# Attention and two MLPs: everything in the transposed domain, heads in pairs, attention of later batches interleaved with MLP units

**Profiler page.** One profiled execution on the slowest core, in us unless ns is written; L12 is line 12 of the kernel. 1 busy time (PEld: TensorE's weight loads), 2 busy tenths in 40 slices (PEclk: granted clock), 3 DMA queues, 4 the chain that ended last, 5 costly groups with the idle time before them and its releaser, 6 DMA issues.

```text
span 1794.6 us, 29017 instructions
## 1 busy us (share of the span) xinstructions
PE 1766.4 (98%) x10272; PEld 1655.9 (92%) x10272; DVE 913.4 (51%) x1595; ACT 706.3 (39%) x1268; POOL 202.1 (11%) x201
## 2 busy tenths in 40 slices
PE   6999999999999999999999999999999999999998
PEld 5999999899999999999999999999999999999997
DVE  7999999743344444444444444444433433343332
ACT  5777777522333323332333233323222322232221
POOL 6666666000000000000000000000000000000000
PEclk9999999999999999999999999999999999999999
DMA  2222224233333233333333333332433333333320
GB/s 73 69 69 72 68 71 139 87 106 116 113 106 103 93 111 101 106 106 106 105 108 100 102 100 106 106 106 89 138 121 106 97 131 121 106 99 128 121 88 31
DMA packets 205744, 180.41 MB, mean 101 GB/s; under 512 B 12497, under 2 KB 179281, under 8 KB 205649
## 3 DMA queue, kind: packets, MB, share of 16 engines
q1 hardware_dynamic: 203280, 173.51, 30.3%
q10 hardware_dynamic: 2368, 5.51, 0.8%
HBM read 173.48 MB, written 5.51 MB: 100 GB/s over the span
## 4 chain that ended last, share of the span: by engine, by line
PE 80%; DVE 0%; issue 0%; ACT 0%
PE h_ps L733 39%; PE y_ps L750 38%; PE h_ps L680 1%; PE h_ps L669 1%; PE h_ps L698 1%; PE h_ps L706 0%; PE y_ps L658 0%; DVE in_nat L891 0%; ACT in_hi L786 0%; DVE in_lo L854 0%; DVE in_lo L851 0%; DVE y_t L927 0%
## 5 line engine op out<-in xcount | busy, mean ns | idle before, releaser
L844 DVE TENSOR_TENSOR w_lo<-w_raw,w_hi 128x768 fp32r<-128x768 f32 x190 | 182.0, 958 | 674.0 <-ACT w_hi L782 674.0
L750 PE MATMUL y_ps<-h_hi,w_hi 128*128 128x448 f32 x1152 | 424.4, 368 | 0.0
L733 PE MATMUL h_ps<-in_hi,w_hi 128*128 128x448 f32 x1152 | 415.9, 361 | 3.1 <-DVE in_lo L851 1.1
L733 PE MATMUL h_ps<-in_hi,w_lo 128*128 128x448 f32 x1152 | 417.9, 363 | 0.0
L750 PE MATMUL y_ps<-h_hi,w_lo 128*128 128x448 f32 x1152 | 417.8, 363 | 0.0
L750 PE MATMUL y_ps<-h_lo,w_hi 128*128 128x448 f32 x1152 | 417.7, 363 | 0.0
L733 PE MATMUL h_ps<-in_lo,w_hi 128*128 128x448 f32 x1152 | 417.4, 362 | 0.0
L781 ACT ACTIVATE w_hi<-w_raw 128x768 fp32r<-128x768 f32 x189 | 159.7, 845 | 538.1 <-PE y_ps L750 538.1
L817 ACT ACTIVATE h_hi<-h_ps 128x448 fp32r<-128x448 f32 x192 | 104.7, 545 | 380.1 <-PE h_ps L733 338.5
L733 PEld LDWEIGHTS h_ps<-in_hi,w_hi 128*128 128x128 f32 x1152 | 215.6, 187 | 19.1 <-DVE in_lo L851 1.5
L733 PEld LDWEIGHTS h_ps<-in_lo,w_hi 128*128 128x128 f32 x1152 | 216.2, 188 | 15.8
(11 more groups left out here) (90 smaller groups left out, 1407.3 us busy)
## 6 DMA issues: line engine op xcount, KB each, us to landing
w_raw<-in_moe_w_ch SPq DMA_DIRECT2D x384, 384.0 KB, 3.8
qk_raw<-in_q SPq DMA_DIRECT2D x48, 112.0 KB, 2.0
qk_raw<-in_k SPq DMA_DIRECT2D x48, 112.0 KB, 2.1
qt_raw<-in_q_t SPq DMA_DIRECT2D x48, 112.0 KB, 2.5
v_nat<-in_v SPq DMA_DIRECT2D x48, 112.0 KB, 2.0
out<-o_nat ACTq DMA_DIRECT2D x12, 336.0 KB, 5.0
out<-in_nat ACTq DMA_DIRECT2D x4, 336.0 KB, 3.1
u_sb<-in_moe_U SPq DMA_DIRECT2D x4, 56.0 KB, 2.5
```

The costliest lines, as they stand in the source:

```text
L733: last = nc.tensor.matmul(h_ps[j % 2][:, :S], w[:, j % NW, c, :], x[:, c, :], start=(c == 0 and t == 0), stop=(c == DC - 1 and t == 2))
L750: last = nc.tensor.matmul(y_ps[c][:, :S], w[:, j % NW, c * P:(c + 1) * P], x[:, j % 2, :], start=(j == 0 and t == 0), stop=(j == FC - 1 an ...
L844: nc.vector.tensor_tensor(w1_lo[:, r], w1_raw[:, r], w1_hi[:, r].bitcast(F32), ALU.subtract)
```

**Timings so far.**

- time, median of 3 runs (lowest, highest): 1796.31 us (1793.86, 1797.29)
- span of the profiled execution: 1794.6 us, 29017 instructions
- PE busy: 1766.4 us (98%), 10272 matmuls
- DVE busy: 913.4 us (51%)
- ACT busy: 706.3 us (39%)
- POOL busy: 202.1 us (11%)
- HBM read, written: 173.48 MB, 5.51 MB

**Task.**

```python
# q, k, v: (4, 12, 448, 64) f32;  moe_w_ch1, moe2_w_ch1: (768, 3072);  moe_w_ch2, moe2_w_ch2: (3072, 768)
def rmsnorm(x, g):
    rms = np.sqrt(np.mean(x * x, axis=-1, keepdims=True) + 1e-06)
    return x / rms * g
q_n, k_n = rmsnorm(q, g_q), rmsnorm(k, g_k)
scores = (1.0 / np.sqrt(64)) * np.matmul(q_n, k_n.transpose(0, 1, 3, 2))
attn = np.exp(scores - np.max(scores, axis=-1, keepdims=True))
attn = attn / (np.sum(attn, axis=-1, keepdims=True) + 1e-09)
x = np.matmul(attn, v).transpose(0, 2, 1, 3).reshape(4, 448, 768)

mu = np.mean(x, axis=-1, keepdims=True)
var = np.mean((x - mu) ** 2, axis=-1, keepdims=True)
xn = (x - mu) / np.sqrt(var + 1e-06) * g_ln
x = x + np.maximum(xn @ w_ch1, 0.0) @ w_ch2            # first MLP

h = x.transpose(0, 2, 1) @ U @ V                       # U (448, 32), V (32, 448)
u = x + h.transpose(0, 2, 1)
out = u + np.maximum(u @ w2_ch1, 0.0) @ w2_ch2         # second MLP
```

**Change tried.** The kernel is rewritten. Activations lie with the channels on partitions from the attention's output to the stored result, and the host turns the output back. The host also lays out q, k and v by pairs of heads and the weights by units of 128 by 768.

- Attention takes two heads at a time, in eight steps per pair. Scores are six matmuls with 64 rows each per block of 112 queries: three terms for each of the two heads, the heads on rows 0 to 63 and 64 to 127. Exponentials are divided by their sum on GpSimd before they are turned. The value product has V as weights and 448 columns of turned exponentials moving: fp32 for the six pairs of batch 0, two single-pass matmuls (high and low part of the exponentials, with V's high and low part side by side in the weights) for the others.
- The first 72 steps (`ALONE`) run by themselves. After them, each step is followed by one MLP unit of 18 matmuls. A unit is one of six hidden blocks or one of six output blocks; four groups of twelve units make a stage. The output of a unit is added to `x_t` by VectorE at once, so that no PSUM bank is held over a stage.
- The 48 transposes per stage between layouts fall away. The layer norm takes its sums over channels with a matmul by a constant, and its squares on ScalarE and GpSimd. For the low-rank mix, 24 transposes per batch (`natural`) remain; its products are as before.

```diff
-                def score(pair, n, i):
...
-                    nc.tensor.matmul(scores[i][:TP, :S], lhs, k_hi[:, slot, :], start=True, stop=False)
-                    nc.tensor.matmul(scores[i][:TP, :S], lhs, k_lo[:, slot, :], start=False,
-                                     stop=True).then_inc(scores_done, 1)
...
-                    for c in range(NI):
-                        last = nc.tensor.matmul(av_ps[:TP, m * D:(m + 1) * D], e_t[:, m, c, :], v_nat[:, slot, c, :],
-                                                start=(c == 0), stop=(c == NI - 1))
...
-            def build_item(s, c):
...
-            def back_item(f, n, bank):
...
+    PER = 8
+    TURN_LAG = VALUE_LAG = 2
+    WHOLE = PB
+    STEPS = PER * (NP_ + 1) + TURN_LAG + VALUE_LAG + 2
+    ALONE = PER * (PB + 3)
+    NR = 3
+    NB = 3
+    NE = 3
...
+        def score_of(n):
+            t, i = divmod(n, PER)
+            return (t, i // 2) if 0 <= t < NP_ and i % 2 == 0 else None
+        def turn_of(n):
+            t, i = divmod(n - PER - TURN_LAG, PER)
+            return (t, i // NI, i % NI) if 0 <= t < NP_ else None
+        def value_of(n):
+            return turn_of(n - VALUE_LAG)
...
+        def score_bank(t, i):
+            return m_ps[:TP, 0:2, :S] if score_alone(t, i) and i % 2 == 0 else s_ps[:TP, :, :S]
+        def value_bank(t, h):
+            return m_ps[:, 2, :S] if value_alone(t, h) and h == 1 else av_ps[:, :S]
...
+        LN_MEAN, LN_SQUARE, LN_VAR, LN_RSTD, LN_IN = 37, 38, 42, 43, 44
+        XS, ZED, MIX_OUT, U_IN = 4, 14, 18, 42
...
+        def walk(start, step, unit):
+            start()
+            for k in range(-ALONE, K):
+                if k + ALONE < STEPS:
+                    step(k + ALONE)
+                unit(k)
...
 @block.gpsimd
...
+                def squares(t):
+                    pool.wait_ge(nat_in[t % 2], 16 * (t // 2 + 1))
+                    if t:
+                        pool.wait_ge(ss_done, t)
+                        pool.wait_ge(khi_done, t)
+                    raw = nat[:, t % 2, 0:2].rearrange("p a h i d -> p (a h i d)")
+                    nc.gpsimd.tensor_tensor(qk_sq[:].rearrange("p a h i d -> p (a h i d)"), raw, raw,
+                                            ALU.mult).then_inc(sq_done, 1)
+                def root(t):
+                    pool.wait_ge(ms_done, t + 1)
+                    if t >= 2:
+                        pool.wait_ge(exp_done, PER * (t - 1))
+                    nc.gpsimd.tensor_tensor(rs[:, t % 2].rearrange("p a h i -> p (a h i)"), qk_ms[:],
+                                            m_half[:TP], ALU.pow).then_inc(rs_done, 1)
+                def normalise(t, i):
+                    pool.wait_ge(rinv_done, NI * t + i + 1)
+                    for h in range(2):
+                        e = e_nat[:, t % 2, h, i, :]
+                        nc.gpsimd.tensor_scalar(e, e, rinv[:, t % 2, h, i:i + 1], 1.0, ALU.mult,
+                                                ALU.mult).then_inc(nrm_done, 1)
+                def add_up(t):
+                    b, c = divmod(t, PB)
+                    if c == 0:
+                        return
+                    if c == 1:
+                        wait(pool, xn_done, DC * b)
+                    pool.wait_ge(xout_done, 2 * t + 2)
+                    if c > 1:
+                        pool.wait_ge(xsum_done, (PB - 1) * b + c - 1)
+                    nc.gpsimd.tensor_tensor(xsum[:], x_t[:, b, 0, :] if c == 1 else xsum[:], x_t[:, b, c, :],
+                                            ALU.add).then_inc(xsum_done, 1)
...
 @block.tensor
...
+                def score(t, i):
+                    if i == 0:
+                        emptied(pe, "k", t)
+                        pe.wait_ge(qlo_done, t + 1)
+                    m = NI * t + i
+                    wait(pe, exp_done, 2 * (m - 1 if score_alone(t, i) else m))
+                    to = score_bank(t, i)
+                    for a, b in ((q_hi, k_hi), (q_hi, k_lo), (q_lo, k_hi)):
+                        for h in range(2):
+                            rows = slice(h * D, (h + 1) * D)
+                            last = nc.tensor.matmul(to[:, h], a[rows, t % 2, i * TP:(i + 1) * TP], b[rows],
+                                                    start=a is q_hi and b is k_hi, stop=a is q_lo)
+                    last.then_inc(s_done, 1)
+                def turn_e(t, h, c):
+                    if c == 0:
+                        pe.wait_ge(nrm_done, PER * t + PER - 1 + h)
+                    to = bank("e", t, h, c)
+                    for i in range(NI):
+                        last = nc.tensor.transpose(to[:TP, i * TP:(i + 1) * TP], e_nat[:, t % 2, h, i, c * TP:(c + 1) * TP],
+                                                   ident[:TP, :TP])
+                    last.then_inc(te_done, 1)
+                def value(t, h, c):
+                    j = PER * t + NI * h + c
+                    if h == 0 and c == 0:
+                        if whole(t):
+                            pe.wait_ge(v_in[t % 2], 16 * (t // 2 + 1))
+                        else:
+                            pe.wait_ge(vst_done, t - WHOLE + 1)
+                    if c == 0:
+                        wait(pe, xout_done, 2 * t + h - 1 if value_alone(t, h) else 2 * t + h)
+                    emptied(pe, "e", t, h, c)
+                    if whole(t):
+                        nc.tensor.matmul(value_bank(t, h)[h * D:(h + 1) * D], v_whole(t)[:, h, c],
+                                         e_all[:, j % NE], start=c == 0, stop=c == NI - 1
+                                         ).then_inc(vc_done, 1)
+                        return
+                    for e in (et_hi, et_lo):
+                        last = nc.tensor.matmul(value_bank(t, h), v_st[:, t % 2, h, c, :], e[:, j % NE, :],
+                                                start=c == 0 and e is et_hi, stop=c == NI - 1 and e is et_lo)
+                    last.then_inc(vc_done, 1)
+                def mean(b):
+                    pe.wait_ge(xsum_done, (PB - 1) * (b + 1))
+                    nc.tensor.matmul(bank("mean", b)[:, :S], mean_w[:], xsum[:], start=True, stop=True).then_inc(te_done, 1)
+                def natural(b, n):
+                    i, half = divmod(n, 2)
+                    if n == 0:
+                        pe.wait_ge(m_free, UN * (b + 1))
+                    to = bank("nat", b, n)
+                    for c in range(DC // 2):
+                        last = nc.tensor.transpose(to[:TP, c * P:(c + 1) * P],
+                                                   x_t[:, b, half * (DC // 2) + c, i * TP:(i + 1) * TP], ident[:])
+                    last.then_inc(te_done, 1)
+                def step(n):
+                    if (at := turn_of(n)):
+                        turn_e(*at)
+                    if (at := score_of(n)):
+                        score(*at)
+                    if (at := prep_of(n)) and at[1] == TURN_K:
+                        turn_k(at[0])
+                    if (at := value_of(n)):
+                        value(*at)
+                def unit(k):
+                    b, r = ln_for(k)
+                    if b is not None:
+                        if r == LN_MEAN:
+                            mean(b)
+                        if r == LN_VAR:
+                            variance(b)
+                        if r == LN_RSTD:
+                            spread(b)
+                    b, r = mix_for(k)
+                    if b is not None:
+                        if XS <= r < XS + 2 * NI:
+                            natural(b, r - XS)
+                        if r in (ZED, ZED + 1):
+                            low_rank(b, r - ZED)
+                        if MIX_OUT <= r < MIX_OUT + DC:
+                            mixed(b, r - MIX_OUT)
+                    if k < 0:
+                        return
+                    s, r, g, a = kind(k)
+                    pe.wait_ge(wlo_done, k + 1)
+                    wait(pe, m_free, k - NB + 1)
+                    if k == 0:
+                        pe.wait_ge(exp_done, 2 * (FIRST + 1))
+                    if k == 2:
+                        pe.wait_ge(xout_done, FIRST_AV + 1)
+                    to = m_ps[:, k % NB]
+                    hidden = is_hidden(k)
+                    x_hi, x_lo = (in_hi, in_lo) if hidden else (h_hi, h_lo)
+                    for c in range(DC):
+                        if hidden and r == 0:
+                            pe.wait_ge(inlo_done, DC * s + c + 1)
+                        if not hidden and a == DC and c >= DC - 2:
+                            pe.wait_ge(m_free, k - DC + c + 1)
+                        for n, (a_w, x) in enumerate(((w_hi, x_hi), (w_hi, x_lo), (w_lo, x_hi))):
+                            last = nc.tensor.matmul(to[:, :S], a_w[:, k % NR, c * P:(c + 1) * P], x[:, c, :],
+                                                    start=c == 0 and n == 0, stop=c == DC - 1 and n == 2)
```

(212 more changed lines are left out.)

1119 lines of the change are left out of this document (412 added, 707 removed).

**Predicted.** TensorE was taken to bound both halves of the kernel before. The terms 13 + 144 + 12 + 1,369 + 168 + 9 + 16 + 12 summed to 1,743 us; the forecast was 1,742 us, between 1,705 and 1,780.

**Outcome.** The edit cost 1.6% of the run time.

The changed kernel takes 1827.02 us, the median of four runs (1821.6 to 1828.35), beside 1796.8 us for the kernel before on the same chip (1793.86 to 1798.7). The ratio is 1.0161, with a 95% interval of 1.0143 to 1.0178: slower by 30 us, where 1,742 us had been forecast.

The account below looks back on a forecast made before the run.

Parts of the forecast that it names:

- The price of a big matmul: Whole kernel: 6,912 big matmuls at 0.198 us each, 1,369 us before and after.
- The stall that was set aside: Interleaved stretch: TensorE's in-order queues stall 0.6 us at each of 120 steps, 72 us, giving 1,815 us; slower overall had 0.07.
- 11.2 us a pair: Interleaved stretch: transposes 2.8, score matmuls 4.8, value matmuls 3.2, K's transposes 0.4 us; fifteen pairs make 168 us.
- 13 us up to the first scores: Start of the kernel: 13 us pass before the first score.
- nine slots of 16 us: First nine pairs of heads, run alone: 16 us each with waits between engines, 144 us in all.
- 12 us for the first layer norm: Before the first MLP matmul: the first layer norm's chain, which nothing hides well, adds about 12 us.
- 15.5 us a pair: Stretch alone: GpSimd's squares, power, K's norm, normalisations and running sum take about 15.5 us, sharing the limit.
- 2.4 us a pair: Attention: if the two heads' score matmuls on separate rows overlap, up to this is won, giving near 1,710 us.
- the 9 + 16 + 12 of the sum: Outside attention: remaining layout transposes 9 us, low-rank mix 16, later layer norms, stage changes and the end some 12.

**Why the prediction was wrong.**

**The outcome in short.** 1,742 us were forecast and 1827.02 us measured, 30 us more than the kernel before. The change does save TensorE work in attention and in the layout transposes, but three things took back more:

- The first 72 steps of attention, which run alone up to the first MLP matmul, take 184.3 us. The kernel before would need about 147 us for that much: 344.6 us less fifteen pairs at 13.2 us.
- The weight loads stood behind the attention loads on SyncE and stalled the interleaved stretch. With the attention loads issued by ScalarE, and nothing else changed, the time fell by 24 us.
- The buffers came to lie in SBUF so that every big matmul takes 0.2027 us in place of 0.2000, 19 us in all. With the activations shifted by 64 bytes alone the time fell by 18 us.

With both edits together the kernel took 1784.03 us, 0.7% less than the kernel before (1797.21 us). So the last two causes are shown by runs. The first is the largest part of the loss, and no run removed it.

**The price of a big matmul.** The prediction counted 202 matmuls in 40 us, took 0.198 us each, and carried 1,369 us unchanged from before to after. The count was too coarse, since the distance is 0.2000 us; this gives 14 us, which belong to both kernels. And "unchanged" was false: the same instructions on the same shapes took 0.2027 us, 6,912 x 0.0027 = 19 us. A padding of 64 bytes before the activations of the changed kernel brought 0.2000 us back and won 18 us. A padding of 192 bytes in the kernel before brought 0.2027 us about and cost 18.5 us. In both slow kernels the activations leave 128 on division of their address by 256, in both fast ones 192; the weights leave 128 in all four. Nothing in the diff shows this: it is where the allocator put things. Whether the position relative to the weights counts, or the activations' own, these runs do not tell apart, nor whether the pattern repeats every 256 bytes or every 128 (the remainders by 128 are 0 and 64).

**The stall that was set aside.** For the interleaved stretch the sum had only the work of TensorE, 11.2 us a pair and 168 us in all, and nothing for waits. The prediction named stalls there as the way to a slower kernel, 0.6 us at every step, and put them at nothing without a reason. The work itself was right: by the undisturbed distances a pair costs 10.7 us, 166 us for the 124 units. But the stretch cost 202.6 us beyond its big matmuls, because of a stall at every eighth step. SyncE issues both the weights (384 KB for every unit) and a pair's 896 KB, and in front of the latter it waits until GpSimd has split V: 13 times, up to 16.5 us, 209.6 us in all. No weight load behind can be issued meanwhile, and the three weight slots run empty. ScalarE then waits for weights for 80 us in all, and the exponentials behind that are late for the next pair's scores. With the pair loads issued by ScalarE these 80 us were gone, the stretch cost 176.5 us, and the time fell by 24 us. Some 10 us beyond the 166 stay, and no run traced them.

Two things delay the weights there, the wait in front of the issue and the pair's bytes in front of theirs. No run changed one of them alone, but the trace weighs them: around 216 us SyncE issued nothing for 16.6 us, and the weights issued just behind the pair's loads landed after 5.9 us where the median is 3.0. The Trainium skill, in "DMA: Bandwidth & Descriptors", section "Issuing engines are not separate DMA queues", says that DMAs of different issuing engines interleave on the same 16 DMA engines, and that issuing from several saves only the sequencer's time to start a DMA, usually small beside the DMA itself. The bytes here were the same and the gain was 24 us: by this weighing the time won lies mostly in front of the issue, in a wait that held up the loads behind it, and not in starting a DMA.

**The stretch alone.** 13 us up to the first scores, nine slots of 16 us, one for each pair of heads, and 12 us for the first layer norm had been forecast, 169 us, and it took 184.3. Up to 124 us all went as forecast (13 + 7 x 16 = 125), but by luck, for another reason than given. GpSimd, held to need 15.5 us a pair, was busy for 12.0 (47.94 of 64 us), and its power over 16 elements took 2.9 us where 3.9 had been summed. TensorE sets the 16 us, idle for only 0.8 of them: an fp32 value product with 448 moving columns takes 0.90 us, where two single passes of 0.2 us had been the lower bound, so the eight of a pair take almost half of it.

What was mis-sized is the end. The last two slots and the layer norm were put at 2 x 16 + 12 = 44 us and took 60. With the layer norm of batch 0 left out they took 44.6 us, so the layer norm costs 16 us and not 12, and the two slots 44.6 and not 32. These are the first pairs that split the value product. With that form for all pairs a pair took 19.8 us on average in place of 16.06, TensorE was busy for 61 us of the 80 from 60 to 140 us, its mean granted clock there fell to 0.77 of its full 2.4 GHz (1.00 in 60 to 124 us with the fp32 form), and the kernel took 1851.13 us. That the split form is also what slows the last two slots is likely, and not shown by a run of its own.

**What was right.** The two heads' score matmuls on rows 0 to 63 and 64 to 127 do overlap: six take 0.79 us, not 1.19. The Trainium skill, in "TensorE: Matmul & The Clock Gate", section "Part 3: Packing small matmuls — row/col tiling", says that matmuls that fill only a part of the array's rows can run at the same time when each is placed in a part of its own, and the trace agrees. The prediction held it for a mere possibility worth 2.4 us a pair; some 0.9 us a pair is what came of it, since a block's scores add 0.97 us to the distance between units where 1.19 had been summed. The terms for what lies outside attention held too: layout, low-rank mix, later layer norms and the end cost 37 us together, the 9 + 16 + 12 of the sum. By start-to-start distances the 96 transposes that come back take 7.9 us of it and the low-rank mix 16.3.

**The sum once more.** 1,743 us forecast, + 15 for the stretch alone, + 32 for the price of a big matmul (about 14 misread, 19 placement), + 35 for stalls and clock in the interleaved stretch, gives 1,825 us, the measured span.

**Beside the kernel before** the balance is: + 38 us up to the first MLP matmul, + 5 in the interleaved stretch (202.6 us where fifteen pairs took 198), + 19 for the pace, - 31 for the rest: 30 us slower, after rounding. The interleaved pairs saved 32 us of work, and the 36 us lost there beyond their work took all of it.

**What to carry to other kernels.**

When one engine is busy for the whole span, compare start-to-start distances of its commonest instruction in the two traces first; where they differ with nothing between them, try a few unused bytes before its operands. Issue the loads that feed a few buffers used in turn (three weight slots here) from an engine where nothing large and nothing that waits for another engine stands in front. Interleaving two stages that the same engine limits hides nothing by itself: it pays only the work it saves (32 us here), and every hand-over between them is one more place to stall (36 us lost here).

**What the runs showed of the hardware that was not expected.**

- Where the moving operands start changes the pace of a matmul of 128 rows, 128 columns of weights and 448 moving columns in single-pass fp32 form: 0.2000 us with 192 left over on division of the address by 256, 0.2027 us with 128 left over, the weights at 128 in all cases, in two different programs, both ways. The last units of the changed kernel have it too, with no DMA of weights and next to no work on other engines.
- An fp32 matmul of 112 rows and 64 weight columns with 448 moving columns takes 0.90 us from its start to the next instruction's (36 of 48 in the first 130 us; the others have idle time or a wait behind them), four and a half times the 0.20 us of a single pass of the same width.
- Replacing that product by two single passes, with the work on other engines that goes with them, made a pair longer and not shorter (19.8 us against 16.06): TensorE's busy share between 60 and 140 us was 0.76 and its mean granted clock 0.77, where it had been busy for 60.7 of 64 us at a clock of 1.00.
- GpSimd's power over 112 x 16 elements takes 2.9 us in the stretch alone, against a mean of 1.95 us for 112 x 8 in the kernel before: not twice.
